# Output stage: the two halves of the weights side by side in products of 384 columns, the finish shared by three engines

**Trace summary.** The page is one execution under the profiler, slowest core; times in us unless marked ns, Lnnn a source line. Parts: engine busy times, 40 slices in busy tenths (PEclk is TensorE's granted clock), DMA queues, the critical chain, the costliest instruction groups (busy, mean ns, idle before and its releaser), DMA issues.

```text
span 3067.5 us, 56281 instructions
## 1 busy us (share of the span) xinstructions
PE 3005.4 (98%) x17402; PEld 2848.1 (93%) x17402; DVE 2481.6 (81%) x4461; ACT 1349.1 (44%) x2669; POOL 1632.8 (53%) x1534
## 2 busy tenths in 40 slices
PE   6898999999999999999999999999999999999999
PEld 4666589999998999999999999999999999999999
DVE  8988778888888887878787787878878787877777
ACT  2333467677775343433343343334334333334443
POOL 7997046777775555545354454535445454553221
PEclk9999999999999999999999999999999999999999
DMA  7886923333334666656566665666666665665452
GB/s 275 285 286 208 317 95 131 112 130 114 119 134 142 245 233 220 232 209 236 214 227 232 221 231 207 237 218 226 231 217 227 219 236 214 222 231 177 133 153 67
DMA packets 213164, 618.40 MB, mean 202 GB/s; under 512 B 19962, under 2 KB 61226, under 8 KB 210922
## 3 DMA queue, kind: packets, MB, share of 16 engines
q1 hardware_dynamic: 202714, 593.84, 55.2%
q10 hardware_dynamic: 10298, 22.72, 2.1%
HBM read 399.75 MB, written 216.66 MB: 201 GB/s over the span
## 4 chain that ended last, share of the span: by engine, by line
PE 89%; POOLq 5%; DVE 2%; issue 1%; POOL 1%; DVEq 1%; DMA 0%; ACT 0%; SPq 0%; ACTq 0%
PE banks L1907 64%; PE banks L1718 12%; POOLq L1251 5%; PE banks L1840 5%; PE banks L1842 3%; PE banks L1821 1%; PE banks L1823 1%; PE banks L1794 1%; POOL head L1249 1%; DVE wl L980 0%; PE banks L1983 0%; PE banks L1799 0%; DMA m_scr<-mst 0%; DVE tap_b L848 0%; DVEq L871 0%
## 5 line engine op out<-in xcount | busy, mean ns | idle before, releaser
L1907 PE MATMUL banks<-zh,wh 128*128 128x384 f32 x3828 | 1286.7, 336 | 7.5 <-DVE rbuf L1047 3.7
L1907 PE MATMUL banks<-zh,wl 128*128 128x384 f32 x3828 | 1280.3, 334 | 0.0
L1907 PE MATMUL banks<-zl,wh 128*128 128x384 f32 x3828 | 1279.6, 334 | 0.0
L1047 DVE TENSOR_TENSOR rbuf<-rbuf,banks 128x384 f32<-128x384 f32 x1161 | 642.3, 553 | 306.1 <-PE banks L1907 269.0
L1907 PEld LDWEIGHTS banks<-zh,wh 128*128 128x128 f32 x3828 | 719.4, 188 | 9.3 <-issue 4.7
L1907 PEld LDWEIGHTS banks<-zl,wh 128*128 128x128 f32 x3828 | 719.7, 188 | 0.0
L1907 PEld LDWEIGHTS banks<-zh,wl 128*128 128x128 f32 x3828 | 719.1, 188 | 0.0
L1288 POOL TENSOR_TENSOR wsum<-wraw 128x384 f32<-128x384 f32 x176 | 178.7, 1016 | 1007.3 <-DVE wl L980 875.8
L1514 ACT ACTIVATE wh<-wsum 128x384 fp32r<-128x384 f32 x704 | 370.8, 527 | 694.2 <-PE banks L1907 688.5
L1514 ACT ACTIVATE wh<-wraw 128x384 fp32r<-128x384 f32 x528 | 278.6, 528 | 499.0 <-PE banks L1907 499.0
L980 DVE TENSOR_TENSOR wl<-wsum,wh 128x384 fp32r<-128x384 f32 x664 | 441.2, 665 | 29.7 <-ACT wh L1514 1.4
(11 more groups left out here) (160 smaller groups left out, 4411.5 us busy)
## 6 DMA issues: line engine op xcount, KB each, us to landing
wraw<-w_pairs SPq DMA_DIRECT2D x176, 768.0 KB, 6.8
rbuf<-y_scr SPq DMA_DIRECT2D x175, 768.0 KB, 5.8
y_scr<-rbuf SPq DMA_DIRECT2D x159, 768.0 KB, 4.0
xin<-x_pad SPq DMA_DIRECT2D x22, 1728.0 KB, 7.9
z_scr<-zsc SPq DMA_DIRECT2D x33, 768.0 KB, 4.3
zraw<-z_scr SPq DMA_DIRECT2D x33, 768.0 KB, 7.5
x_scr<-x1s SPq DMA_DIRECT2D x22, 576.0 KB, 3.2
mbuf<-m_scr SPq DMA_DIRECT2D x33, 384.0 KB, 3.3
```

Of the source, the lines that this page charges most:

```text
L1047: dve.tensor_tensor(part, part, dst(k, i), ALU.add).then_inc(r_done, 1)
L1907: last = pe.matmul(dst, l[w][:, q, :], r[par][:, operand, q, :], start=starts and q == 0 and t == 0, stop=q == 2 and t == 2, skip_group_ch ...
```

**Old kernel.**

| | before |
|---|---|
| time, median of 3 runs | 3073.09 us (3069.98 to 3073.44) |
| the profiled execution: time, span | 3069.34 us, 3067.5 us |
| granted TensorE clock, mean | 0.995 of full speed |
| busy, of the span: PE, DVE, ACT, POOL | 98%, 81%, 44%, 53% |
| busy from 2850 to 2900 us (output stage): PE, DVE, ACT, POOL | 50.00, 39.64, 24.03, 13.08 us |
| busy from 3040 to 3067 us (the end): PE, DVE, ACT, POOL | 22.70, 16.53, 8.60, 0.00 us |

**Computes.**

```python
def _moe2_ref(x, w_theta, w_tok_r, w_tok_i, w_ch):
    theta = x @ w_theta
    zr, zi = x * np.cos(theta), x * np.sin(theta)
    y = np.einsum('ts,bsd->btd', w_tok_r, zr) + np.einsum('ts,bsd->btd', w_tok_i, zi)
    u = x + y
    return u + np.maximum(u @ w_ch, 0.0)      # x: (4, 4224, 192), w_ch: (192, 192)
```

**Change tried.** A quarter's ten products of 192 columns become six: for each of the two batches, one of 384 columns with the high and the low part of the weights side by side, one of 192 (low part of u with the high part of the weights), and one of 384 for the remaining 64 channels. One bank holds one batch, 192 columns of the one half and 192 of the other, so a quarter uses both banks. ScalarE copies the second halves to SBUF, VectorE adds them to the first halves, ScalarE applies relu in place, and GpSimd adds u. The products of a quarter wait for the sum of the quarter before it.

```diff
--- before.py
+++ after.py
@@ -284,10 +284,9 @@
 
         E = ExitStack()
         wc_raw = alloc(E, "wc_raw", [P, 2, D])
-        wch = alloc(E, "wch", [P, D], F32R)
-        wcl = alloc(E, "wcl", [P, D], F32R)
-        wchr = alloc(E, "wchr", [P, D], F32R)
-        wclr = alloc(E, "wclr", [P, D], F32R)
+        wc = alloc(E, "wc", [P, 2, D], F32R)
+        wcr = alloc(E, "wcr", [P, 2, D], F32R)
+        o_low = [alloc(E, f"o_low{k}", [P, 2, D]) for k in range(2)]
         u3 = [alloc(E, f"u3{k}", [P, B, D]) for k in range(4)]
         u3_rest = [alloc(E, f"u3_rest{k}", [P, B * D2]) for k in range(4)]
         eh = [alloc(E, f"eh{h}", [P, 2 * P], F32R) for h in range(2)]
@@ -319,6 +318,7 @@
         u3r_ready = sem("u3r_ready")
         et_ready, eh_ready, el_ready = sem("et_ready"), sem("eh_ready"), sem("el_ready")
         ep_ready, o_ready = sem("ep_ready"), sem("o_ready")
+        o_kept, o_sum, o_relu = sem("o_kept"), sem("o_sum"), sem("o_relu")
         o_out = [sem(f"o_out{k}") for k in range(4)]
 
         banks = top.enter_context(nc.psum_tensor("banks", [P, 8, 512], F32))
@@ -1160,24 +1160,23 @@
                     last = dve.tensor_tensor(er_out(u, e, 1), er_in(u, e), f32(er_out(u, e)), ALU.subtract)
                 last.then_inc(el_ready, 1)
 
-            def finish_e(number, u, t, h, before):
-
-                dve.wait_ge(ep_ready, number)
+            def sum_e(number, u, before):
+
+                dve.wait_ge(o_kept, number)
                 wait(dve, o_out[u], 64 * before)
-                dve.scalar_tensor_tensor(ost[u][:], banks[:, 6 + u % 2, 0:BH].rearrange("p (b d) -> p b d", b=2),
-                                         0.0, t[:, 2 * h:2 * h + 2, 0:D], ALU.max, ALU.add).then_inc(o_ready, 1)
+                dve.tensor_tensor(ost[u][:], banks[:, 6:8, 0:D], o_low[u % 2][:], ALU.add).then_inc(o_sum, 1)
 
             def low_pair(p, u):
                 low_e(4 * p + (u + 1), u)
 
-            def finish_pair(p, i4, u):
-                i, h = QUARTERS[u]
-                finish_e(4 * p + (u + 1), u, u3[2 * (i4 % 2) + i], h, p)
+            def sum_pair(p, u):
+                sum_e(4 * p + (u + 1), u, p)
 
             def add_final(p, k, i):
 
                 if i == 3:
                     dve.drain()
+                    wait(dve, o_ready, 4 * (p - 1))
                 dve.wait_ge(mm_done, mixed(LAST, p, i))
                 j, h = ADDS[i]
                 dve.tensor_tensor(u3[2 * (k % 2) + j][:, 2 * h:2 * h + 2, 0:D], rbuf[k][:, j, 2 * h:2 * h + 2, :],
@@ -1201,13 +1200,13 @@
                         low_left(LAST, i)
                     if first and i == 3:
                         dve.wait_ge(ech_ready, 2)
-                        dve.tensor_tensor(wcl[:], wc_raw[:, 0], f32(wch[:]), ALU.subtract)
-                        dve.tensor_tensor(wclr[:], wc_raw[:, 1], f32(wchr[:]), ALU.subtract).then_inc(ecl_ready, 1)
+                        dve.tensor_tensor(wc[:, 1], wc_raw[:, 0], f32(wc[:, 0]), ALU.subtract)
+                        dve.tensor_tensor(wcr[:, 1], wc_raw[:, 1], f32(wcr[:, 0]), ALU.subtract).then_inc(ecl_ready, 1)
                     if not first:
+                        if i > 1 and i < 6:
+                            sum_pair(p - 1, i - 2)
                         if i < 4:
                             low_pair(p - 1, i)
-                        if i > 1 and i < 6:
-                            finish_pair(p - 1, i4 + 3, i - 2)
 
             for i4 in range(4):
                 step_e(0, i4)
@@ -1221,23 +1220,24 @@
             add_left(LAST, 0, 1)
             low_pair(E0, 0)
             dve.wait_ge(mm_done, mixed(LAST, NPAIR, 1))
+            dve.wait_ge(o_ready, 4 * E0)
             dve.drain()
             dve.tensor_tensor(u3[0][:, 2:4, 0:D], rl[:, 2:4, :], side[0].rearrange("p (b d) -> p b d", b=2),
                               ALU.add).then_inc(r_done, 1)
             low_pair(E0, 1)
-            finish_pair(E0, E0, 0)
+            sum_pair(E0, 0)
             low_pair(E0, 2)
             dve.wait_ge(mm_done, mixed(LAST, NPAIR, 2))
             dve.tensor_tensor(u3[0][:, 0:2, 0:D], rl[:, 0:2, :], side[1].rearrange("p (b d) -> p b d", b=2),
                               ALU.add).then_inc(r_done, 1)
-            finish_pair(E0, E0, 1)
+            sum_pair(E0, 1)
             low_pair(E0, 3)
-            finish_pair(E0, E0, 2)
+            sum_pair(E0, 2)
             low_pair(NPAIR, 0)
-            finish_pair(E0, E0, 3)
+            sum_pair(E0, 3)
             low_pair(NPAIR, 1)
-            finish_e(4 * NPAIR + 1, 0, u3[0], 1, NPAIR)
-            finish_e(4 * NPAIR + 2, 1, u3[0], 0, NPAIR)
+            sum_pair(NPAIR, 0)
+            sum_pair(NPAIR, 1)
 
 
         @block.gpsimd
@@ -1361,11 +1361,29 @@
             chunk(0, 1)
             with pool.Fori(1, NG - 1) as c:
                 chunk(c)
-            with pool.Fori(0, 3) as jj:
+            def finish_e(number, u, t, h):
+                pool.wait_ge(o_relu, number)
+                pool.tensor_tensor(ost[u][:], ost[u][:], t[:, 2 * h:2 * h + 2, 0:D], ALU.add).then_inc(o_ready, 1)
+
+            def finish_pair(p, i4):
+                for u, (i, h) in enumerate(QUARTERS):
+                    finish_e(4 * p + (u + 1), u, u3[2 * (i4 % 2) + i], h)
+
+            for i4 in range(4):
+                sums(NG - 1, 0, i4)
+                if i4:
+                    finish_pair(i4 - 1, i4 - 1)
+            with pool.Fori(1, 3) as jj:
                 for i4 in range(4):
                     sums(NG - 1, jj, i4)
-            for i4 in range(3):
-                sums(NG - 1, 3, i4)
+                    finish_pair(pair(jj, i4) - 1, i4 + 3)
+            for i4 in range(4):
+                if i4 < 3:
+                    sums(NG - 1, 3, i4)
+                finish_pair(11 + i4, i4 + 3)
+            finish_pair(15, 15)
+            finish_e(4 * NPAIR + 1, 0, u3[0], 1)
+            finish_e(4 * NPAIR + 2, 1, u3[0], 0)
 
 
         @block.scalar
@@ -1662,6 +1680,16 @@
             def high_pair(p, u):
                 high_e(4 * p + (u + 1), u)
 
+            def keep_e(p, u):
+                number = 4 * p + (u + 1)
+                act.wait_ge(ep_ready, number)
+                wait(act, o_sum, number - 2)
+                act.activation(o_low[u % 2][:], banks[:, 6:8, D:2 * D], ACT.Copy).then_inc(o_kept, 1)
+
+            def relu_e(p, u):
+                act.wait_ge(o_sum, 4 * p + (u + 1))
+                act.activation(ost[u][:], ost[u][:], ACT.Relu).then_inc(o_relu, 1)
+
             def rest_of_u3(k, h, number):
                 act.wait_ge(r_done, number + 2)
                 act.activation(u3_rest[k][:, P * h:P * h + P].rearrange("p (b r) -> p b r", b=2),
@@ -1680,8 +1708,12 @@
                         left_w(LAST, i)
                     if first and i == 3:
                         act.wait_ge(ec_in, 48)
-                        for hi, raw in ((wch[:], wc_raw[:, 0]), (wchr[:], wc_raw[:, 1])):
+                        for hi, raw in ((wc[:, 0], wc_raw[:, 0]), (wcr[:, 0], wc_raw[:, 1])):
                             act.activation(hi, raw, ACT.Copy).then_inc(ech_ready, 1)
+                    if not first and i > 2:
+                        relu_e(p - 1, i - 3)
+                    if not first and i > 1 and i < 6:
+                        keep_e(p - 1, i - 2)
                     if not first and i < 4:
                         high_pair(p - 1, i)
                     if i > 2:
@@ -1698,11 +1730,23 @@
             high_pair(NPAIR - 1, 0)
             high_pair(NPAIR - 1, 1)
             rest_of_u3(0, 1, mixed(LAST, NPAIR, 1))
+            keep_e(NPAIR - 1, 0)
             high_pair(NPAIR - 1, 2)
             rest_of_u3(0, 0, mixed(LAST, NPAIR, 2))
+            keep_e(NPAIR - 1, 1)
+            relu_e(NPAIR - 1, 0)
             high_pair(NPAIR - 1, 3)
+            keep_e(NPAIR - 1, 2)
+            relu_e(NPAIR - 1, 1)
             high_pair(NPAIR, 0)
+            keep_e(NPAIR - 1, 3)
+            relu_e(NPAIR - 1, 2)
             high_pair(NPAIR, 1)
+            relu_e(NPAIR - 1, 3)
+            keep_e(NPAIR, 0)
+            relu_e(NPAIR, 0)
+            keep_e(NPAIR, 1)
+            relu_e(NPAIR, 1)
 
             for u, h in ((0, 1), (1, 0)):
                 act.wait_ge(o_ready, 4 * NPAIR + (u + 1))
@@ -1989,13 +2033,13 @@
 
             def product_e(number, u):
                 pe.wait_ge(el_ready, number)
-                wait(pe, o_ready, number - 2)
+                wait(pe, o_sum, number - 1)
                 hi, lo, both = eh[u % 2], el[u % 2], er[u % 2]
                 for b in range(2):
                     col = slice(P * b, P * b + P)
-                    last = accumulate(banks[:, 6 + u % 2, D * b:D * b + D],
-                                      ((hi[:, col], wch[:]), (hi[:, col], wcl[:]), (lo[:, col], wch[:]),
-                                       (both[:, col], wchr[:]), (both[:, col], wclr[:])))
```

(3 more changed lines are left out.)

**Estimate beforehand.** The prediction took TensorE's issue time in the output stage as the bound: 3073.1 - 12 (wider products) + 5 (longer tail) + 2.5 (collisions) = 3068.6 us. It predicted 3068.5 us, range 3063 to 3075.

**After the run.** The kernel needs nearly the same time, 0.31% more.

The kernel after the change took 3080.24 us (median of 8 runs, 3078.57 to 3083.9), the kernel before 3070.88 us beside it (8 runs, 3069.83 to 3073.44). The ratio is 1.0031, 95% interval 1.0022 to 1.0040: slower by about 9.4 us. The profiled execution took 3078.91 us.

What follows compares the result with a forecast made beforehand.

Steps and rivals of the forecast that it cites:

- TensorE sets the pace, and the wider products save 11 to 12 us: Output stage: TensorE issues back to back; six products take 0.93 us against 1.10, saving 11 to 12 us over 66 quarters.
- Copy and sum nearly fit into the shadow of a token product: Between quarters: copy, sum and latencies take 1.3 us beside a 1.59 us token product; allowed 0 to 0.4 us per pair, 2.5 in all.
- the meeting of GpSimd's adds with the weight differences: Output stage: GpSimd's adds, 1.2 us each, meet VectorE's weight differences; covered by the allowance of about 2.5 us in all.
- The weight difference takes 617 ns on average: VectorE: weight differences, which read SBUF alone, already average 617 ns; an operation that reads PSUM takes 0.56 us.
- The end grows by about 5 us: After the last product: one operation of 0.56 us becomes copy, sum, relu and add, unshaded; the tail grows about 5 us.
- 0.2 us of latencies: Between quarters: an estimate added to copy (about 0.53 us) and sum (about 0.56 us), giving 1.3 us.
- The other side: Output stage: copy and sum miss the shadow at three quarters per pair by 0.4 us, 19 us, ending at 3085; slower: chance 0.12.

**Why the prediction was wrong.**

The main cause: TensorE's products of a quarter now wait for VectorE's sum of the quarter before, and that sum stood, in VectorE's order, behind a weight difference (L980, the low parts of the next pair's weights) that GpSimd's work stretched from 0.55 to as much as 1.4 us. In the trace that is 13.5 us of waits, 1.04 us in each of 13 pairs (0.29 at the second quarter, 0.07 at the third, 0.68 at the fourth). With the sum moved ahead of the weight difference, and all the work kept, the waits vanished and the time fell from 3080.24 to 3066.85 us; with GpSimd's add cut to 8 of 192 columns they vanished as well, and the time fell to 3065.77 us.

- **TensorE sets the pace, and the wider products save 11 to 12 us.** Right. Four products of 384 and two of 192 columns took 0.92 us where ten of 192 had taken 1.10, and the stage without the waits was 11.2 us shorter than before (240.35 against 251.58 us). The 1.3 us for which the products of the kernel before had waited all lay behind the stage.
- **Copy and sum nearly fit into the shadow of a token product, with 0 to 0.4 us per pair, 2.5 us in all.** This step failed, by size. Copy and sum themselves do fit: with the sum ahead of the weight difference no wait was left in the stage. What was mis-sized is the meeting of GpSimd's adds with the weight differences, which the prediction had named. It measured 1.04 us per pair, and with the slower start of a product that had waited (0.25 us to the next start, not 0.17) the stage cost 15.9 us more than without (256.25 - 240.35), not 2.5. With that term as measured the sum comes out: 3070.9 (the 8 runs of the kernel before; the prediction started from 3073.1, the median of three) - 11.2 + 15.9 + 4.9 = 3080.5 us, against 3080.24 measured.
- **The weight difference takes 617 ns on average.** Here the size went astray: an average over operations that were hit and many that were not was taken for the price. The trace of the kernel before has the price of a single hit, here in a timeline of all engines, ahead of the output stage:

```profile
...
2760.22 1.01 POOL L1291 TENSOR_TENSOR wsum<-wraw 128x384 f32<-128x384 f32 x1
...
2760.38 1.26 DVE L980 TENSOR_TENSOR wl<-wsum,wh 128x384 fp32r<-128x384 f32 x1
...
2763.50 0.55 DVE L980 TENSOR_TENSOR wl<-wraw,wh 128x384 fp32r<-128x384 f32 x1
...
```

  VectorE's operation that started 0.16 us after GpSimd's took 1.26 us; the one that GpSimd left alone took 0.55. After the change the hits also came at the same places in 13 of the 15 pairs, since the schedule repeats. In the first pair GpSimd's weight sums (L1288) had started at 2796.96, 0.86 us ahead of the next weight difference, which kept 0.57 us; behind the last add of that pair they started 0.13 us ahead of one, which took 1.29:

```profile
...
2813.69 1.02 POOL L1288 TENSOR_TENSOR wsum<-wraw 128x384 f32<-128x384 f32 x1
...
2813.82 1.29 DVE L980 TENSOR_TENSOR wl<-wraw,wh 128x384 fp32r<-128x384 f32 x1
...
```

  Two of a pair's adds started ahead of a weight difference, too: one by about 0.5 us (it then took 0.90 to 0.94), one by 0.03 to 0.16 us (1.27 to 1.40). A mean can't tell of that; whether two operations meet is a matter of their starts.
- **The order of starts decides.** In the first pair the weight differences started first and kept their 0.55 us, while GpSimd's adds grew to 1.29 and 1.34 us; in the next 13 pairs it was the other way round at two of a pair's four adds. The page "SBUF — State Buffer" of the Trainium skill, section "Who interferes with whom", says that a VectorE instruction with two SBUF inputs contends with a GpSimd instruction that reads SBUF, and that "issue order, not op shape, decides who blocks". The trace agrees: 1.38 us for VectorE at 2858.64 with GpSimd first, 1.29 us for GpSimd at 2807.73 with VectorE first, while the sum, which reads one input from PSUM, took 0.54 to 0.56 us throughout; with the sum moved ahead, 46 of the 66 sums ran beside a GpSimd operation, and none took over 0.56 us.
- **Slow weight differences alone cost nothing.** With the old products, the wait on the quarter before last and the finish shared out as in the change, they were as slow (0.828 us on average) and the stage took 251.58 us, exactly that of before. So the collisions cost time only together with products that wait for the quarter right before.
- **The end grows by about 5 us.** Right: 4.9 us. The last quarters wait for copy and sum with nothing between them, and relu and add follow. The prediction's 0.2 us of latencies between copy, sum and product, for which it names no row, is near what the chain after shows: 0.03 us from copy to sum and 0.14 from sum to product.
- **The other side.** The prediction's strongest way to a slower kernel was waits of 1.2 us per pair, to 3085 us; that is the case that came, with 1.04, and 0.12 was too small a chance for it.
- **What stays open.** The timeline tells the two kinds of collision apart in part. The differences right ahead of the sums of the second and third quarters were hit by adds, and the products behind waited 0.07 and 0.68 us. The one right ahead of the first quarter's sum was not hit (0.55 us); that sum started 0.8 us after its copy, since VectorE came late from two hits by weight sums (1.29 and 0.82 us in the second pair), and the products behind waited 0.29 us. This is read from rows; GpSimd's adds at their full size with the weight sums in their old place were not tried.

**What to carry to other kernels.**

When a change takes a buffer's second copy away, follow the releasing chain operation by operation on each in-order engine, and price each with its worst row and not with its mean; operations that meet at one point of a loop can meet in every turn, as in 13 of 15 pairs here. Work that releases a buffer belongs ahead of work that is needed later: that change of order turned 3080.24 into 3066.85 us. And an addition moved to an idle engine is not free if its operations hold up those of a busier one.

**What was not expected of the hardware.**

- GpSimd's add of 16 elements per partition took 0.22 us in 38 of 66 rows, where that of 384 took 0.99 us at least: a 24th of the work still took over a fifth of the time. The mean of 0.355 us hides that the other 28, all beside a weight difference of VectorE, took 0.42 to 0.64 us.
- With VectorE's sum ahead of its weight difference, TensorE's clock fell at the end of the profiled execution. The busy times and the granted clock (PEclk) by stretch:

```profile
...
core 0: us, PE busy (x) PEld busy (x) DVE busy (x) ACT busy (x) POOL busy (x), PEclk, DMA share, GB/s
3040.00:3048.00 8.00, 6.52 (x42) 6.12 (x41) 4.98 (x13) 3.80 (x13) 0.20 (x1) 1.00 0.19 44
...
3050.40:3059.00 8.60, 6.64 (x21) 5.59 (x21) 3.12 (x8) 3.58 (x11) 3.82 (x4) 0.50 0.28 64
...
```

  The products had waited 1.52 us for a sum until 3048.05 and were waiting 0.94 us for the next until 3050.47; in between the clock fell to 0.50 of full speed, the 1.2 GHz level, and the next product then starts 0.32 us after one of 384 columns, not 0.17. In the kernel after the change the products waited 1.52, 0.94 and 0.94 us as well, and the clock stayed at 1.00 up to 3070 us, past these three. The part behind the stage took 26.0 us with the early fall and 23.8 in the kernel after, whose end is written the same, so that some 2.2 us hang on when the clock falls.
